# Soft MoE and top-2 MoE behind a causal tap filter: filter first, one pass over x

### What is the reference?

```python
# x (4, 3584, 192), weight (8 heads, 7 taps): causal filter of each head's 24 columns over the tokens
w = softmax(weight, axis=-1)
x = einsum('hk,bskhg->bshg', w, windows_of_7(x)).reshape(14336, 192)
# soft MoE: 8 experts of 4 slots, F = 1024
logits = x @ phi                      # (14336, 32)
d = softmax(logits, axis=0)           # over the tokens
slot_in = d.T @ x
slot_out[e] = relu(slot_in[e] @ moe_w1[e]) @ moe_w2[e]
x = softmax(logits, axis=1) @ slot_out
# top-2 MoE with noisy gates, 8 experts, F = 1024
noisy = x @ w_gate + log1p(exp(x @ w_noise)) * noise
out = sum over the two best e: gate * (relu(x @ moe2_w1[e]) @ moe2_w2[e])
```

### What does the change do?

The taps are applied first: x is laid out with token t*128 + p on partition p, so that a block of 128 consecutive tokens is multiplied by a banded 128x128 matrix per head (384 columns at a time), and the six tokens before a block enter by a second small matmul over 32 partitions. The filtered x stays in SBUF for two chunks. In 14 steps of 8 blocks each, the kernel turns the filtered x, computes logits with the slots on the partitions (four column groups of 32), keeps a running column maximum, takes the exponentials, turns them back and adds the slot inputs, rescaled by the change of the maximum. x is read once, and so is moe2_w2 (one scale per expert in place of one for all); moe2_w1 is read only where the slot matrices are made, and these are scaled by a sum of magnitudes measured from the product. The store of zeros to the output moves behind the weight loads; a second list of row numbers serves the scatter, since the output is in token order and the gathered rows are not.

```diff
...
+    NSB = T // CH
+    ST = 8
+    STEPS = T // ST
+    COLS = CH * GRP
...
+    x_v = x.rearrange("b s d -> (b s) d").rearrange("(t p) d -> p t d", p=P)
+    noise_v = noise.rearrange("(t p) e -> t (p e)", p=P)
...
+            def load_x(i):
+                if i >= 2:
+                    sp.wait_ge(cv_ps, 8 * (i - 1))
+                sp.dma_start(x_ring[:, i % 2, :, :], x_v[:, i * CH:(i + 1) * CH, :]).then_inc(x_in[i % 2], 16)
+            def load_tail(i):
+                first = (-i * CH) % (T // B)
+                parts = [(0, CH)] if first >= CH else [(a, b) for a, b in ((0, first), (first + 1, CH)) if a < b]
+                for g in range(4):
+                    for a, b in parts:
+                        t = i * CH + a - 1
+                        sp.dma_start(tail[32 * g + 32 - PAD:32 * g + 32, i % 2, a:b, :],
+                                     x_v[P - PAD:P, t:t + b - a, 2 * GRP * g:2 * GRP * (g + 1)]
+                                     ).then_inc(tail_in[i % 2], 16)
...
-            load_x(NCH)
-            load_x(NCH + 1)
...
-            for n in range(NCH, 2 * NCH):
-                load_w2(n - NCH + E, t_w2_v)
-                if n + 2 < 2 * NCH:
-                    load_x(n + 2)
...
+            sp.wait_ge(lg_ps, STEPS)
+            load_w1(6)
+            for e in range(3):
+                sp.wait_ge(w2_lo, 5 + e)
+                load_w2(e)
+            sp.wait_ge(w1s_used, 2)
+            load_w1(7)
+            load_w2(4)
+            sp.wait_ge(w2_lo, 8)
+            load_w2(3)
+            sp.wait_ge(w1s_used, 4)
+            load_w2(5)
+            sp.wait_ge(w1s_used, 6)
+            load_w2(6)
+            load_w2(7)
...
+            def column_exp(u):
+                act.wait_ge(nm_ready, u + 1)
+                if u >= 2:
+                    act.wait_ge(rows_ps, 2 * u - 2)
+                a.activation(lgt[:, u % 2, :], ps[:, 6, 0:2 * P], ACT.Copy).then_inc(d_exp, 1)
+                a.activation(dt[:, u % 2, :], ps[:, 6, 0:2 * P], ACT.Exp, bias=nmh[:, u:u + 1],
+                             accum_out=ssum[:, u:u + 1]).then_inc(d_exp, 1)
+            def d_rows(u):
+                act.wait_ge(rows_ps, 2 * u + 1)
+                if u >= 2:
+                    act.wait_ge(g_ps, u - 1)
+                a.activation(d_row[:, u % 2, :], ps[:, 6, 2 * P:4 * P], ACT.Copy).then_inc(d_ready, 1)
...
-            def a_high(i):
-                act.wait_ge(a_ps, 2 * i + 2)
-                a.activation(a_halves[:, i, 0, :], ps[:, i, :], ACT.Copy).then_inc(a_hi, 1)
...
+                a.activation(cT_room[:, i * BANK:(i + 1) * BANK], ps[:, i, :], ACT.Abs,
+                             accum_out=l1[:, i:i + 1]).then_inc(l1_ready, 1)
+            act.wait_ge(sk_ready, 1)
+            for i in range(E // 2):
+                a.activation(a_halves[:, i, 0, :], ps[:, i, :], ACT.Copy, scale=sk[:, i:i + 1]).then_inc(a_hi, 1)
...
+            for k in range(TAPS):
+                step(v.tensor_scalar(is_tap[:, k, :], shift_of, float(PAD - k), None, ALU.is_equal))
...
+            for k in range(TAPS):
+                last = v.copy_predicated(band[:, :, :], is_tap[:, k, :].unsqueeze(1).to_broadcast([P, H, 32 + PAD]),
+                                         w_all[:, :, k:k + 1].to_broadcast([P, H, 32 + PAD]))
+                if k + 1 < TAPS:
+                    step(last)
+            last.then_inc(band_ready, 1)
...
+            def column_max(u):
+                dve.wait_ge(lg_ps, u + 1)
+                step(v.tensor_reduce(mrg[:, 3:4], ps[:, 6, 0:2 * P], AX.X, ALU.max))
+                if u:
+                    v.scalar_tensor_tensor(nmh[:, u:u + 1], mrg[:, 3:4], -1.0, nmh[:, u - 1:u], ALU.mult, ALU.min
+                                           ).then_inc(nm_ready, 1)
+                else:
+                    v.tensor_scalar(nmh[:, 0:1], mrg[:, 3:4], -1.0, None, ALU.mult).then_inc(nm_ready, 1)
+                dve.wait_ge(nm_ready, u + 1)
...
+            def w2_top(k):
+                dve.wait_ge(t2_in[k % 4], 16 * (k // 4 + 1))
+                e = T2_ORDER[k]
+                v.tensor_reduce(w2m[:, e:e + 1], t2s(k), AX.XY, ALU.max, apply_absolute_value=True).then_inc(part_max, 1)
...
+            def c_centre(u):
+                rows = cg[:, ST * u:ST * (u + 1), 0:NS].rearrange("p (g k) s -> p g k s", k=2)
+                m = rst[:, 0, ST * u:ST * (u + 1)].rearrange("p (g k) -> p g k", k=2)
+                raw = ps[:, 7, 0:2 * P].rearrange("p (k g s) -> p g k s", k=2, s=NS)
+                dve.wait_ge(rows_ps, 2 * u + 2)
+                step(v.tensor_reduce(m, raw, AX.X, ALU.max))
+                v.tensor_tensor(rows, raw, m.unsqueeze(3).to_broadcast([P, 4, 2, NS]), ALU.subtract).then_inc(c_cent, 1)
...
+            def slot_sum(u):
+                dve.wait_ge(g_ps, u + 1)
+                bank = 7 if u + 1 < STEPS else 1
+                if u:
+                    dve.wait_ge(r_ready, u)
+                    v.scalar_tensor_tensor(g_acc[:, :], g_acc[:, :], rsc[:, u:u + 1], ps[:, bank, 2 * P:2 * P + D],
+                                           ALU.mult, ALU.add).then_inc(g_sum, 1)
+                else:
+                    v.tensor_copy(g_acc[:, :], ps[:, bank, 2 * P:2 * P + D]).then_inc(g_sum, 1)
...
+            for u in range(STEPS + 1):
+                if u:
+                    column_max(u - 1)
+                if u < STEPS:
+                    if u:
+                        dve.wait_ge(lg_ps, u)
+                    dve.wait_ge(xt_ps, 4 * u + 2)
+                    v.tensor_copy(xt[:, 0, BANK:2 * BANK], ps[0:DC, xt_bank(u, 1), :]).then_inc(xt_dve, 1)
+                    if u - 1 in MAX_AT:
+                        w2_scale(MAX_AT[u - 1])
+                    if u in MAX_AT:
+                        w2_top(MAX_AT[u])
+                    for k in LOW_AT.get(u, ()):
+                        low_half(k)
+                    if u:
+                        c_centre(u - 1)
+                        c_sum(u - 1)
+                        slot_sum(u - 1)
...
+            low_half(5)
+            c_sum(STEPS - 1)
+            low_half(6)
+            low_half(7)
...
+            def a_low(i):
+                dve.wait_ge(a_hi, i + 1)
+                v.scalar_tensor_tensor(a_halves[:, i, 1, :], ps[:, i, :], sk[:, i:i + 1], a_halves[:, i, 0, :],
+                                       ALU.mult, ALU.subtract).then_inc(a_lo, 1)
...
+            l1_top()
             top(1, 1)
+            a_scales()
...
+            def conv(r, g):
+                s, h = r // 2, 2 * g + r % 2
+                unit_free(pe, 4 * r + g if r < 2 else 8 * r - 4 + g)
+                if r % 2 == 0 and g == 0:
+                    pe.wait_ge(x_in[s % 2], 16 * (s // 2 + 1))
+                t_.matmul(ps[:, cv_bank(r, g), 0:COLS], toep[:, h, :], x_ring[:, s % 2, :, h * GRP:(h + 1) * GRP],
+                          start=True, stop=False, skip_group_check=True)
+            def edges(r):
+                s = r // 2
+                if r % 2 == 0:
+                    pe.wait_ge(tail_in[s % 2], 16 * 4 * (s // 2 + 1) * (s % 2 + 1))
+                    if s % 2:
+                        pe.wait_ge(tail_zero, s // 2 + 1)
+                for g in range(4):
+                    part = slice(32 * g, 32 * g + 32)
+                    t_.matmul(ps[0:PAD, cv_bank(r, g), 0:COLS], band[part, 2 * g + r % 2, 32:32 + PAD],
+                              tail[part, s % 2, :, r % 2 * GRP:(r % 2 + 1) * GRP],
+                              start=False, stop=True, skip_group_check=True).then_inc(cv_ps, 1)
+            def turn(u, f):
+                c, half = f // 2, f % 2
+                unit_free(pe, (8 + 8 * u if u < STEPS - 1 else 4 + 8 * u) + f)
+                if u % 2 == 0 and half == 0:
+                    pe.wait_ge(cv_dve, 2 * (u + 1) + c + 1)
+                    pe.wait_ge(cv_act, 2 * (u + 1) + c + 1)
+                for b in range(4):
+                    mm = t_.transpose(ps[0:DC, xt_bank(u, f), b * P:(b + 1) * P],
+                                      xc[:, u // 2 % 2, u % 2 * ST + 4 * half + b, c * DC:(c + 1) * DC], ident[:, :])
+                mm.then_inc(xt_ps, 1)
...
+            def logits(u):
+                pe.wait_ge(xt_act, 3 * u + 3)
+                pe.wait_ge(xt_dve, u + 1)
+                if u:
+                    pe.wait_ge(d_ready, u)
+                else:
+                    pe.wait_ge(nz_ready, 2)
+                for c in range(2):
+                    for g in range(4):
+                        mm = t_.matmul(ps[NS * g:NS * (g + 1), 6, 0:2 * P], phi_s[:, c, :],
+                                       xt[:, c, 2 * P * g:2 * P * (g + 1)], start=c == 0, stop=c == 1,
+                                       skip_group_check=True)
+                mm.then_inc(lg_ps, 1)
...
+            def turn_rows(u):
+                pe.wait_ge(d_exp, 2 * u + 2)
                 for k in range(2):
-                    for c in range(2):
```

(264 more changed lines are left out.)

591 lines of the change are left out of this document (191 added, 400 removed).

### What does the profiler show before the change?

The page is one execution under the profiler, slowest core; times in us unless marked ns, Lnnn a source line. Parts: engine busy times, 40 slices in busy tenths (PEclk is TensorE's granted clock), DMA queues, the critical chain, the costliest instruction groups (busy, mean ns, idle before and its releaser), DMA issues. The chain is left out here.

```text
span 941.4 us, 25959 instructions
## 1 busy us (share of the span) xinstructions
PE 883.7 (94%) x7807; PEld 715.0 (76%) x7808; DVE 635.2 (67%) x1524; ACT 460.8 (49%) x961; POOL 347.4 (37%) x385
## 2 busy tenths in 40 slices
PE   6999989998786979999999999999999999999995
PEld 5999979996543447888777777777777778777773
DVE  3132254458489959888777777777777777777773
ACT  2222221223141645555666666666666666666662
POOL 6000000001001033333346666656666566666552
PEclk9999998999765979999999999999999999999998
DMA  7457897999986022333344444454444444444541
GB/s 247 135 168 242 248 347 217 320 334 257 283 216 220 0 73 79 90 90 89 103 110 112 114 111 112 106 116 110 110 116 106 112 110 114 110 113 105 117 113 26
DMA packets 93722, 138.89 MB, mean 148 GB/s; under 512 B 10764, under 2 KB 63356, under 8 KB 91752
## 3 DMA queue, kind: packets, MB, share of 16 engines
q1 hardware_dynamic: 75224, 120.77, 43.3%
q0 software_dynamic: 17536, 16.91, 10.8%
q10 hardware_dynamic: 912, 0.52, 0.2%
HBM read 63.41 MB, written 27.77 MB: 97 GB/s over the span
## 5 line engine op out<-in xcount | busy, mean ns | idle before, releaser
L1600 PE MATMUL ps<-w2hl,x_ring 128*128 x1848 | 339.4, 327 | 0.0
L1252 DVE SCALAR_TENSOR_TENSOR x_ring<-ps,x_ring 128x512 f16<-128x512 f32 x462 | 297.0, 685 | 17.7 <-ACT x_ring L748 14.5
L748 ACT ACTIVATE x_ring<-ps 128x512 f16<-128x512 f32 x462 | 250.7, 594 | 107.7 <-PE ps L1579 105.1
L1600 PEld LDWEIGHTS ps<-w2hl,x_ring 128*128 128x128 f16 x1848 | 171.3, 98 | 90.7 <-issue 1.0
L600 POOL DMA_INDIRECT stage<-pay_rows,row_id x146 | 142.7, 978 | 256.6 <-PE ps L1579 187.9
L611 POOL DMA_INDIRECT out_rows<-x_ring,row_id x146 | 182.6, 1250 | 58.3 <-issue 42.5
L1604 PE MATMUL ps<-w2hl,x_ring 128*128 x1848 | 190.9, 247 | 1.0 <-DVE x_ring L1252 1.0
L1604 PEld LDWEIGHTS ps<-w2hl,x_ring 128*128 128x128 f16 x1848 | 160.0, 98 | 31.4 <-DVE x_ring L1252 1.3
L1579 PE MATMUL ps<-c,x_ring 96*128 96x128 f16 x1848 | 142.5, 220 | 0.5 <-DVE c L1245 0.5
L1579 PEld LDWEIGHTS ps<-c,x_ring 96*128 96x128 f16 x1848 | 120.8, 98 | 0.8 <-issue 0.7
L754 ACT ACTIVATE x_ring<-ps,scl 128x192 f32<-128x192 f32 x146 | 61.6, 422 | 116.0 <-PE ps L1604 116.0
(11 more groups left out here) (329 smaller groups left out, 718.1 us busy)
## 6 DMA issues: line engine op xcount, KB each, us to landing
x_ring<-a_room SPq DMA_DIRECT2D x231, 192.0 KB
x_ring<-in_x SPq DMA_DIRECT2D x14, 1536.0 KB, 7.2
stage<-in_moe_w SPq DMA_DIRECT2D x24, 768.0 KB, 11.4
out_rows<-zero SPq DMA_DIRECT2D x14, 768.0 KB, 10.4
a_room<-in_moe_w SPq DMA_DIRECT2D x13, 768.0 KB, 11.6
gate_room<-in_moe_w SPq DMA_DIRECT2D x8, 768.0 KB, 12.5
stage<-pay_rows,row_id POOLq DMA_INDIRECT x146, 2.8
out_rows<-x_ring,row_id POOLq DMA_INDIRECT x146, 2.3
```

Of the source, the lines that this page charges most:

```text
L748: a.activation(hh[:, m % 2, 4 * half:4 * half + 4, :].rearrange("p j q -> p (j q)"), ps[:, 2 + 2 * (m % 2) + half, :], ACT.Relu).then_inc( ...
L1252: last = v.scalar_tensor_tensor(hl[:, m % 2, 4 * half:4 * half + 4, :].rearrange("p j q -> p (j q)"), ps[:, 2 + 2 * (m % 2) + half, :], 0. ...
L1600: t_.matmul(ps[:, 6 + b % 2, 0:2 * D], hh[:, m % 2, j, :], w, start=k == 0 and j == 0, stop=False)
```

### How long did it take before?

| quantity | before |
|---|---|
| time, median of 3 | 943.09 us (942.78 to 944.14) |
| profiled execution, span | 941.4 us |
| TensorE busy | 883.7 us (94%) |
| VectorE busy | 635.2 us (67%) |
| ScalarE busy | 460.8 us (49%) |
| GpSimd busy | 347.4 us (37%) |
| HBM read, written | 63.41 MB, 27.77 MB |

### What was expected?

TensorE was taken to bound the kernel up to 224 us; with one pass of about 10 us per step, slot experts begin near 171 us, 53 us earlier, less about 4 given back: 894 us expected, within 868 to 926.

### Faster or slower?

The kernel now needs 6.4% less time.

The kernel after takes 882.86 us (median of 4 runs, 878.94 to 888.46) against 943.26 us for the kernel before, a ratio of 0.9363 (95% interval 0.9326 to 0.9400). The profiled execution spans 883.0 us.

What follows compares the result with a forecast made beforehand.

Steps and rivals of the forecast that it cites:

- the limit and the path: Up to 224 us: TensorE is the limit, and shortening the two passes over x moves the end, 53 us earlier.
- The sum of matmuls: Single pass over x: TensorE's matmuls and transposes total 102 to 129 us, 7.3 to 9.2 per step.
- the lower sum: Each step of the pass: 7.3 us of TensorE work if four row groups of edge matmuls run together.
- The step of 10 us: Each step of the pass: estimated 10 us, including waits as logits go to VectorE, ScalarE and back to TensorE.
- The strongest way to the other side: Pass over x: hand-overs idle TensorE, its clock falls, steps take 14 us or more; about 947 us; chance of slower 0.05.
- the band matrices ready at 20 us: Start of the pass over x: bands ready at about 20 us, before the steps begin.
- The tail of the pass: End of the pass, before the slot experts: a tail of 5 us.
- The 4 us to be given back in the gate stage: After the pass: slot weights arriving, plus a reduction and four low-half passes on VectorE in the gate stage, together about 4 us.

### Why was the prediction right, and where its sum was not?

**The main cause.** The kernel became faster by 60 us because the stretch ahead of the slot experts was set by TensorE's work on x, and the change leaves less of it: 204.96 us of TensorE's busy time from 11 to 224 us before, 120.02 us from 13.3 to 162 us after. The first slot expert begins at 164.04 us in place of 225.90, 61.9 us earlier. The loop at the end runs as before: 600.5 us from its first matmul to the end of the span before, 600.7 us after. Of the kernel before, that stretch (in us: span, busy time of TensorE, of its weight loads, VectorE, ScalarE and GpSimd, TensorE's clock, DMA share, GB/s) and TensorE's first matmul of the slot experts, of the slot matrices and of the loop:

```profile
11.00:224.00 213.00, 204.96 (x1318) 198.39 (x1316) 86.50 (x94) 56.63 (x83) 10.38 (x53) 0.98 0.81 253
...
225.90 1.92 PE L1437 MATMUL ps<-stage,x_ring 96*32 96x512 f32 x16 [0.38 <-DVE x_ring L926]
...
268.03 1.07 PE L1500 MATMUL ps<-stage,slot_s 96*32 96x512 f32 x2
...
340.92 0.42 PE L1569 MATMUL ps<-ident,stage 128*96 128x128 f16 x2 [5.95 <-DVE stage L1270]
```

The same of the kernel after:

```profile
13.30:162.00 148.70, 120.02 (x962) 67.47 (x962) 83.47 (x193) 66.87 (x162) 17.48 (x65) 0.92 0.53 143
...
164.04 3.64 PE L1562 MATMUL ps<-stage,slot_in 96*32 96x512 f32 x16 [0.99 <-DVE slot_in L1003]
...
206.15 3.64 PE L1613 MATMUL ps<-stage,slot_out 96*32 96x512 f32 x16
...
282.30 0.42 PE L1679 MATMUL ps<-ident,stage 128*96 128x128 f16 x2 [5.98 <-DVE stage L1371]
```

The forecast named this as the limit and the path, and that held. Fewer bytes did not do it alone: the kernel before without its second reading of x and w2 took 940.87 us where the kernel before took 941.64 beside it (ratio 0.9987, 0.9975 to 0.9999). Less work for TensorE did not do it alone either: without the sums of three taps the kernel before took 934.36 us, though 36 us of TensorE's work were gone (112 matmuls of 0.325 us), because TensorE then waited 19.5 us for x with the queues full at 309 GB/s. With both it took 913.36 us. So in the kernel before TensorE was the first limit and the bytes the second, close beneath, and the change lowers both (the DMA share ahead of the slot experts is 0.53 in place of 0.81). The forecast did not say that fewer bytes were a condition of the gain. How much the changed kernel needs the single reading is not shown: it was not run with a second one.

**The sum of matmuls.** The forecast put TensorE's work at 7.3 us per step if the four small matmuls for the block edges run together and 9.2 if they do not. They run together: four of them over 32 partitions each take 0.76 us, where four in a row would take 2.6 by the 0.65 us of a banded matmul of as many columns (an estimate, as no run has a small one alone), a gain of 3.4. The Trainium skill's page "TensorE: Matmul & The Clock Gate", section "Why this matters for your kernels", gives 3.07 for four matmuls of 32 rows and 512 columns; the trace agrees in kind, with a little more. A short step lasted 7.96 us with 0.24 us of waiting in it, 0.4 above the lower sum.

**The step of 10 us.** The forecast allowed 10 us per step for handing logits from engine to engine. The average was (157.55 - 28.00) / 13 = 9.97 us, but for another reason, so the term was right by luck. The chain of hand-overs costs little: of the thirteen distances from one step's logits to the next's, nine were 7.6 to 8.5 us. The other four were 12.3 to 14.8 us, each with a wait of 4.95 to 6.54 us for VectorE, which stood behind GpSimd: there the all-reduce of a weight maximum and the multiply that scales the rows of c (the softmax over the slots) alternate, and each change of operation left GpSimd idle for 5.9 us or more. At each of the thirteen changes the trace has two instructions MODIFY_POOL_CONFIG on GpSimd's sequencer. With the multiply moved to VectorE they are gone but for the pair ahead of the first all-reduce, the all-reduces begin as soon as the maxima are there, and the kernel took 857.66 us, 25 us less than the changed kernel (23 by the ratios to the kernel before, 0.9114 against 0.9363). This is where a part of the possible gain went, and nothing in the forecast pointed to it.

The Trainium skill's page "GPSIMD Engine Reference", section "2.1 Instruction dispatch", says that the first call of a freshly loaded routine of GpSimd pays about 6 us for loading its code, counted from MODIFY_POOL_CONFIG on, with no instruction in the profile. The trace agrees in kind: each gap follows a pair of that instruction and lasts 5.9 us or more. But the gaps come at every change between the two operations, in both directions (5.9 to 9.1 us from multiply to all-reduce; from all-reduce to multiply 7.0 to 7.3 us six times and 11.3 once), and not at a first call only. That the gap hangs on the change of operation is shown by the run without the changes; that loading code is what fills it rests on that page of the Trainium skill.

**The clock.** The strongest way to the other side was that the hand-overs leave TensorE idle enough for its clock to fall, and each step lasts 14 us or more. (The forecast priced that at 947 us; its own terms, 943 + 3 for a pass that ends at 227 us + 4 given back, make 950.) The four long steps show such a fall, behind the wait for GpSimd: after 5.34 us without work TensorE's slot sums took 1.51 us in place of 0.86, and the granted clock from 119 to 122 us was 0.50, the lower of its two levels (1.2 and 2.4 GHz). This cost far less than the wait: without its wait the long step from 108.41 to 122.86 us lasted 9.11 us and the short one from 84.24 to 92.20 us 7.72, so about 1.4 us. And it did not last: in the short steps from 76 to 100 us, with TensorE busy for 23.35 of 24 us, the clock was 1.00.

**What was mis-sized.** The forecast was 894 us, 11 us above the 882.86 measured. It had the slot experts begin at 171 us and they began at 164.04, 7.0 sooner; the largest part of this is the start, for it had the band matrices ready at 20 us and the first matmul came at 13.26. It also counted from 224 us in the kernel before, whose slot experts began at 225.90, which is 1.9 more. The tail of the pass was about right (5 us forecast, 5.4 from the end of the last logits to the first slot expert). The 4 us to be given back in the gate stage were 3.3, but they were not split as forecast: the slot matrices begin 61.9 us earlier (206.15 against 268.03), as the slot experts do, so the slot weights cost no more waiting than before, and the loop begins 58.6 us earlier (282.30 against 340.92). In between VectorE has four low-half passes that ScalarE had before, of 0.74 us each, 3.0 us in all.

### What carries over to other kernels?

Where two limits lie close together, taking one away shows little: in the kernel before, reading x and w2 only once gave 0.8 us, leaving out the sums of three taps 7.3, and both together 28.3. Cut the work of the busiest engine and the bytes together, and test them as a pair. A row that already packs matmuls into groups of 32 is a fair price for another packing: column groups gained 3.5 in the slot experts of the kernel before (1.48 us in place of 5.2), and row groups gained 3.4 here. On GpSimd, look at what alternates in its program and not at its busy share: an engine that was busy for 2.87 of 45 us held up TensorE for 5 us at a time.

### What did the runs show of the hardware that was not expected?

- GpSimd idled 5.9 to 9.1 us, once 11.3, at each of thirteen changes between the partition all-reduce and an elementwise multiply, in most of them with nothing that the profile names as the reason. Each of these gaps has two instructions MODIFY_POOL_CONFIG at its start, on GpSimd's sequencer; all-reduces in a row, or with a memset between, have none and began as soon as VectorE's maximum was there (0.35 us each). Moving the multiply away was worth 25 us.
- With the queues full (DMA share 1.00) the second pass of the kernel before without three taps moved 309 GB/s, below the 334 to 347 of the kernel's busiest stretches, so a floor for the time worked out from those rates was too low.
